# The gate products of the last 256 tokens, the place of their down products, and the operand order of the experts' up products

**Profiler page.** One profiled execution on the slowest core, in us unless ns is written; L12 is line 12 of the kernel. 1 busy time (PEld: TensorE's weight loads), 2 busy tenths in 40 slices (PEclk: granted clock), 3 DMA queues, 4 the chain that ended last, 5 costly groups with the idle time before them and its releaser, 6 DMA issues. The chain is left out here.

```text
span 1365.1 us, 29743 instructions
## 1 busy us (share of the span) xinstructions
PE 1213.3 (89%) x10525; PEld 848.5 (62%) x10526; DVE 850.2 (62%) x1501; ACT 633.8 (46%) x1171; POOL 514.5 (38%) x713
## 2 busy tenths in 40 slices
PE   1356879989999899999899999999999999999997
PEld 0246766767766667766667777777755555555554
DVE  6977989988998888988989984311512222222221
ACT  4555576676676576776676755434011111001110
POOL 2346647547537536366476450100011111111110
PEclk9766769999999999999999999999999999999999
DMA  3812212211312111222131200000585210001000
GB/s 94 248 36 54 54 36 54 53 48 37 83 37 58 46 48 37 75 44 65 24 78 30 60 13 22 10 12 12 197 309 210 95 60 30 31 27 33 20 15 1
DMA packets 124754, 85.16 MB, mean 62 GB/s; under 512 B 86056, under 2 KB 118902, under 8 KB 124240
## 3 DMA queue, kind: packets, MB, share of 16 engines
q1 hardware_dynamic: 120656, 74.00, 19.3%
q0 software_dynamic: 3968, 9.45, 2.1%
HBM read 70.63 MB, written 10.81 MB: 60 GB/s over the span
## 5 line engine op out<-in xcount | busy, mean ns | idle before, releaser
L1026 PE MATMUL ph<-xT,w_in_sb 128*128 128x256 f32 x1152 | 275.3, 387 | 0.3 <-DVE gT L1255 0.3
L1009 PE MATMUL acc<-w_out_sb,gT 128*128 128x392 f32 x768 | 274.4, 495 | 0.0
L1206 DVE TENSOR_TENSOR feat<-feat,decay 96x1536 f32<-96x1536 f32 x112 | 205.3, 1833 | 51.9 <-PE sc L935 47.4
L1026 PEld LDWEIGHTS ph<-xT,w_in_sb 128*128 128x128 f32 x1152 | 212.5, 191 | 32.8 <-issue 0.7
L1536 ACT ACTIVATE hid<-p 128x512 f32<-128x512 f32 x62 | 37.0, 597 | 337.0 <-PE pht L1594 248.0
L1009 PEld LDWEIGHTS acc<-w_out_sb,gT 128*128 128x128 f32 x768 | 140.9, 190 | 77.2
L1584 PE MATMUL p<-ring,xgT 128*128 x372 | 169.9, 593 | 2.2 <-DVE xgT L1716 1.3
L1605 PE MATMUL po<-ring,hidT 128*128 x496 | 165.2, 486 | 0.7 <-DVE hidT L1723 0.7
L389 POOL TENSOR_TENSOR scan<-total 128x64 f32<-128x64 f32 (+4 forms) x105 | 76.0, 723 | 232.6 <-ACT total L685 220.8
L609 POOL COPY attn<-near 32x384 f32<-32x384 f32 x64 | 92.5, 1445 | 146.4 <-DVE near L1212 143.6
L1605 PEld LDWEIGHTS po<-ring,hidT 128*128 128x128 f32 x496 | 91.9, 190 | 58.9 <-issue 1.4
(11 more groups left out here) (196 smaller groups left out, 2044.2 us busy)
## 6 DMA issues: line engine op xcount, KB each, us to landing
ring<-in_moe_w SPq DMA_DIRECT2D x16, 1536.0 KB, 13.1
ra<-in_a_re SPq DMA_DIRECT2D x32, 144.0 KB, 2.9
ra<-in_a_im SPq DMA_DIRECT2D x32, 144.0 KB, 3.0
rq<-in_q SPq DMA_DIRECT2D x32, 144.0 KB, 3.0
rk<-in_k SPq DMA_DIRECT2D x32, 144.0 KB, 3.0
rows<-in_q SPq DMA_DIRECT2D x64, 72.0 KB, 2.2
rows<-in_k SPq DMA_DIRECT2D x64, 72.0 KB, 2.3
vt<-in_v SPq DMA_DIRECT2D x64, 72.0 KB, 2.2
```

Of the source, the lines that this page charges most:

```text
L1009: mm = pe.matmul(acc[t][:, 0:DM + NE], gT[:, par, f2 * TP + t * P:f2 * TP + (t + 1) * P], w_out_sb[:, 2 * j + f2, :], start=(j == 0 and f2 ...
L1026: mm = pe.matmul(ph[par][:, f2 * TP:(f2 + 1) * TP], w_in_sb[:, kk, (2 * j + f2) * P:(2 * j + f2 + 1) * P], xT[:, kk, p * TP:(p + 1) * TP], ...
L1206: nc.vector.tensor_mul(both, both, factor).then_inc(updated, 1)
```

**Old kernel.**

| what | before |
|---|---|
| time, median of 3 | 1368.51 us |
| profiled execution: its time, its span | 1366.9 us, 1365.1 us |
| PE busy | 1213.3 us, 89% |
| DVE, ACT, POOL busy | 850.2, 633.8, 514.5 us |
| mean granted TensorE clock | 0.956 of full speed |
| attention with dense layer, up to | about 871 us |
| dense groups alone (the tail) | about 871 to 967 us |
| routing | about 967 to 997 us |
| experts | about 997 us to the end |

**Task.**

```python
# 1: linear attention with complex decay, 4 batches x 8 heads x 768 positions x 48
S = a_n[t] * S + outer(k[t], v[t]);  y[t] = real(q[t] @ S)
x = y as [3072 tokens, 384]
# 2: dense layer, w_in [384, 2048], w_out [2048, 384]
h = x @ w_in
g = maximum(h, 0) + log1p(exp(-abs(h)))
x2 = g @ w_out
# 3: mixture of 8 experts, each w1 [384, 1024], w2 [1024, 384]; one expert for each token
logits = x2 @ w_gate + modality_bias[modality_id]
e = argmax(logits);  gate = softmax(logits)[e]
out = gate * (maximum(x2 @ w1[e], 0) @ w2[e])
```

**Change tried.**

- The `tail` moves out of the first block: the barrier now stands between the attention and the last 17 groups, which run at the head of the second block.
- For the last piece (groups 88 to 95) the softplus results are all kept. PE first makes only the 8 gate columns (`gates`), and ACT copies these logits; the 384-wide down products (`late`) come two between the last gates, two before the routing's counting product, and four before its placing product, in the place of two runs of identity products. ACT stores these rows' `x2` after the routing's `Exp`.
- An expert's up product takes 128x128 blocks of `w1` as stationary operand and the tokens as moving one, so the hidden rows come out transposed; their transposes and the copies behind them are gone. For each step ACT and DVE copy one half of `w1` each from the ring to one of two fixed buffers (`put_w1`).
- The ring of expert weights holds 5 experts instead of 6 and shares its room with the dense layer's tensors and some of the attention's. One expert is loaded ahead of the first gathers instead of two.

```diff
--- before.py
+++ after.py
...
-RING = 6
+RING = 5
+EXPERT = KD * FE + KE * DM
+DENSE_WORDS = KD * FF + FF // P * (DM + NE) + KD * S + 8 * TP
...
+LAST_PIECE = B * PB - 1
+FIRST_LAST = LAST_PIECE * FG
+FIRST_TAIL = (B - 1) * PB * FG + FG - LAG
...
+def dense_take_x2(act, d, m, gates=True):
+
+    wait(act, d.x2_out, m * 32 + 16)
+    act.wait_ge(d.g_used, (m + 1) * FG + FREE)
+    for t in range(2):
+        copy = act.activation(d.x2_sb[:, t, :], d.acc[t][:, 0:DM], ACT.Copy)
+        if gates:
+            copy = act.activation(d.logits[:, bass.ds(m * (2 * NE) + t * NE, NE)], d.acc[t][:, DM:DM + NE], ACT.Copy)
+        copy.then_inc(d.x2_ready, 1)
...
+def dense_down(pe, d, n, j, par, m, halves=(0, 1), kept=False):
+
+    if 0 in halves:
+        pe.wait_ge(d.g_ready, n + 1 + FREE)
+        if j == 0:
+            wait(pe, d.x2_ready, m * 2 + FREE)
+    wide = DM if kept else DM + NE
+    g = d.last_gT[:, j, :] if kept else d.gT[:, par, :]
+    for f2 in halves:
+        for t in range(2):
+            mm = pe.matmul(d.acc[t][:, 0:wide], g[:, f2 * TP + t * P:f2 * TP + (t + 1) * P],
+                           d.w_out_sb[:, 2 * j + f2, 0:wide], start=(j == 0 and f2 == 0),
+                           stop=(j == FG - 1 and f2 == 1))
+    if 1 in halves:
+        mm.then_inc(d.g_used, 1)
...
+def finish_route_and_experts(nc, w1, w2, x2_dram, out, d):
...
-        ring1 = sb("ring1", [P, RING, KD, FE])
-        ring2 = sb("ring2", [P, RING, KE, DM])
+        ident, logits, token_bias, x2_out = d.ident, d.logits, d.token_bias, d.x2_out
+        ring1 = d.ring[:, :, 0:KD * FE].rearrange("p e (k f) -> p e k f", k=KD)
+        ring2 = d.ring[:, :, KD * FE:EXPERT].rearrange("p e (k f) -> p e k f", k=KE)
...
-        at_row = sb("at_row", [P, NT, P])
+        step_w1 = [sb(f"step_w1_{i}", [P, KD, FE]) for i in range(2)]
+        at_row = step_w1[1][:, :, :].rearrange("p k (n r) -> p (k n) r", r=P)
...
-        hid = sb("hid", [P, FE])
-        hidT = sb("hidT", [P, FE])
+        hidT = [sb(f"hidT{i}", [P, FE]) for i in range(2)]
...
+        def put_w1(eng, copy, i, s, x):
+
+            place = eng.value_load(which_i[0:1, bass.ds(i, 1)], min_val=0, max_val=RING - 1)
+            need = eng.value_load(loads_i[0:1, bass.ds(i, 1)], min_val=1, max_val=NE)
+            eng.wait_ge(loaded, need)
+            wait(eng, up_done, i * 2 + x - 3)
+            half = slice(x * 512, (x + 1) * 512)
+            copy(step_w1[s][:, :, half], ring1[:, bass.ds(place, 1), :, half].rearrange("p o k f -> p (o k) f")
+                 ).then_inc(w1_put[x], 1)
...
-            for e in range(2):
+            sp.wait_ge(d.small_in, 32)
+            load(0)
+            for m in range(LAST_PIECE - PB + 1, LAST_PIECE + 1):
+                dense_store(sp, d, x2_dram, m)
+            say_loaded(0)
+            sp.wait_ge(gathered[1], 16)
+            for e in range(1, RING):
                 load(e)
-            for e in range(2):
-                say_loaded(e)
-            sp.wait_ge(gathered[1], 16)
-            for e in range(2, RING):
-                load(e)
-            for e in range(2, RING):
+            for e in range(1, RING):
                 say_loaded(e)
...
+            for n in range(FIRST_TAIL, FIRST_LAST + FG):
+                if n % FG == 2:
+                    dense_take_x2(act, d, n // FG - 1)
+                dense_soft(act, d, n, n % 2)
+            act.wait_ge(gates_done, 1)
+            for t in range(2):
+                at = (2 * LAST_PIECE + t) * NE
+                act.activation(logits[:, at:at + NE], po[t][:, 0:NE], ACT.Copy).then_inc(gates_taken, 1)
             act.wait_ge(rstep, 3)
             act.activation(t2[:, :], t1[:, :], ACT.Exp).then_inc(exped, 1)
 
-            def relus(i):
+            def copy(out, in_):
+                return act.activation(out, in_, ACT.Copy)
+
+            def relus(i, s, more=True):
                 for x in range(2):
                     act.wait_ge(up_done, i * 2 + x + 1)
                     if x == 0:
-                        wait(act, h_turned, i * 2)
-                    act.activation(hid[:, x * 512:(x + 1) * 512], p1[x][:, :], ACT.Relu).then_inc(relu_done, 1)
-
-            relus(0)
-            with act.Fori(1, STEPS) as i:
-                relus(i)
+                        wait(act, step_done, i)
+                    act.activation(hidT[s][:, x * 512:(x + 1) * 512], p1[x][:, :], ACT.Relu).then_inc(relu_done, 1)
+                    if x == 0 and more:
+                        put_w1(act, copy, i + 2, s, 0)
+
+            dense_take_x2(act, d, LAST_PIECE, False)
+            act.wait_ge(plan_ready, 1)
+            put_w1(act, copy, 0, 0, 0)
+            act.wait_ge(placed, 1)
+            put_w1(act, copy, 1, 1, 0)
+            relus(0, 0)
+            with act.Fori(0, (STEPS - 3) // 2) as ip:
+                for s in range(2):
+                    relus(ip * 2 + s + 1, 1 - s)
+            relus(STEPS - 2, 1, False)
+            relus(STEPS - 1, 0, False)
...
+            def gates(n):
+
+                pe.wait_ge(d.g_ready, n + 1 + FREE)
+                j = n - FIRST_LAST
+                for f2 in range(2):
+                    for t in range(2):
+                        mm = pe.matmul(po[t][:, 0:NE], d.last_gT[:, j, f2 * TP + t * P:f2 * TP + (t + 1) * P],
+                                       d.w_out_sb[:, 2 * j + f2, DM:DM + NE], start=(j == 0 and f2 == 0),
+                                       stop=(j == FG - 1 and f2 == 1))
+                if j == FG - 1:
+                    mm.then_inc(gates_done, 1)
+
+            def late(j):
+                dense_down(pe, d, FIRST_LAST + j, j, None, LAST_PIECE, kept=True)
+
+            for n in range(FIRST_TAIL, FIRST_LAST + FG):
+                dense_up(pe, d, n, n % FG, n % 2, n // FG % PB, B * UB * 80 if n % FG == 0 else None)
+                if n - 2 < FIRST_LAST:
+                    dense_down(pe, d, n - 2, (n - 2) % FG, n % 2, (n - 2) // FG)
+                else:
+                    gates(n - 2)
+            late(0)
+            gates(FIRST_LAST + FG - 2)
+            late(1)
+            gates(FIRST_LAST + FG - 1)
+            late(2)
+            late(3)
             pe.sem_inc(step_done, 1)
-            keep_warm(24)
             pe.wait_ge(made, 9)
             pe.wait_ge(chosen_ready, 1)
             flat = chosen[:, :, :].rearrange("p e n -> p (e n)")
             pe.matmul(pc[:, 0:NE * NT], earlier[:, :], flat, start=True, stop=True)
             pe.matmul(pc[:, 256:256 + NE * NT], ones[:, :], flat, start=True, stop=True).then_inc(counted, 1)
-            keep_warm(38)
+            for j in range(4, FG):
+                late(j)
             pe.wait_ge(worth_ready, 2)
...
             def up(i, s, x):
 
-                place = pe.value_load(which_i[0:1, bass.ds(i, 1)], min_val=0, max_val=RING - 1)
                 if x == 0:
-                    need = pe.value_load(loads_i[0:1, bass.ds(i, 1)], min_val=1, max_val=NE)
-                    pe.wait_ge(loaded, need)
                     pe.wait_ge(x_taken, i + 1)
+                pe.wait_ge(w1_put[x], i + 1)
                 wait(pe, relu_done, i * 2 + x - 1)
-                for kk in range(KD):
-                    mm = pe.matmul(p1[x][:, :], xgT[s][:, kk * P:(kk + 1) * P],
-                                   ring1[:, bass.ds(place, 1), kk, x * 512:(x + 1) * 512].rearrange("p o f -> p (o f)"),
-                                   start=(kk == 0), stop=(kk == KD - 1))
+                for y in range(4):
+                    f0 = (x * 4 + y) * P
+                    for kk in range(KD):
+                        mm = pe.matmul(p1[x][:, y * P:(y + 1) * P], step_w1[s][:, kk, f0:f0 + P],
+                                       xgT[s][:, kk * P:(kk + 1) * P], start=(kk == 0), stop=(kk == KD - 1))
                 mm.then_inc(up_done, 1)
-
-            def turn_h(i):
-                for x in range(2):
-                    pe.wait_ge(relu_done, i * 2 + x + 1)
-                    wait(pe, h_taken, i * 2 + x - 1)
-                    for y in range(4):
-                        mm = pe.transpose(pht[x][:, y * P:(y + 1) * P],
-                                          hid[:, x * 512 + y * P:x * 512 + (y + 1) * P], ident[:, :])
-                    mm.then_inc(h_turned, 1)
...
-                        pe.wait_ge(h_taken, i * 2 + kk // 4 + 1)
-                    mm = pe.matmul(po[s][:, 0:DM], hidT[:, kk * P:(kk + 1) * P],
+                        pe.wait_ge(relu_done, i * 2 + kk // 4 + 1)
+                    mm = pe.matmul(po[s][:, 0:DM], hidT[s][:, kk * P:(kk + 1) * P],
...
             def step(i, s, k):
 
                 up(i + 1, 1 - s, 0)
-                turn_h(i)
                 up(i + 1, 1 - s, 1)
                 turn_x(i + 2, s, k)
                 down(i, s)
...
+            for g in range(FIRST_TAIL - 1, FIRST_LAST + FG):
+                dense_softplus(dve, nc, d, g, g % 2, None if g < FIRST_LAST else d.last_gT[:, g - FIRST_LAST, :])
```

(181 more changed lines are left out.)

82 lines of the change are left out of this document (16 added, 66 removed).

**Outcome.** Run time went down by 0.67%.

The changed kernel takes 1360.78 us (median of 7 runs, 1355.9 to 1364.37) against 1369.43 us of the kernel before on the same chip: a ratio of 0.9933, 95% interval 0.9915 to 0.9951. It is 8.65 us or 0.7% faster, about a third of the 25 us that the forecast adds up to, and the time lies above the forecast's range.

The account below looks back on a forecast made before the run. PE was taken to bound the kernel in all three places touched; 18 us (expert steps), 6.5 (routing) and 1 (end) sum to about 25 us, so 1343 us, between 1332 and 1358; faster by over 0.5% with 0.87.

Parts of the forecast that it names:

- the expert steps: Up product's 48 records take about 5.5 us where halves and transposes took 6.04: 0.57 us less a step, 18 us in 31.
- the routing: Around the routing: 8.5 us earlier, 3.5 us charged for the barrier, 0.6 us more for four late products; net 6.5 us.
- the end: End of the kernel, without exposed transposes: gives 1 us.
- the sentence that the copies of `w1` run on DVE and ACT: Expert steps: the copies of w1 run on DVE and ACT, busy for 22 and 10 us of 100 in this stage.
- The prediction's way to a slower time: Weight copies or 48 short matmuls hold PE up: at 0.15 us a record, 1.2 us more each step, about 1397 us; slower 0.06.
- Gates and late products: Routing: 21 us of down records leave; 7.4 us gates and 5.1 us late products enter; four late products lose 0.6 us.
- The moved barrier: Its 2.1 us idle leaves the routing but returns behind the attention, where PE waits for other engines: charged 3.5 us.

**Why the prediction was wrong.**

The prediction was 1343 us, made of 18 us in the expert steps, 6.5 us around the routing and 1 us at the end; measured were 1360.78 us. Almost the whole miss is one wait that the sum did not hold.

**Main cause: PE waits 15.28 us for the second expert's weights in step 1, and the half clock behind it (0.54 of full speed granted over the next 5.19 us) costs about 2.5 us.** ACT copies that expert's weights for step 2 between its two ReLUs of step 0, and step 1's up product needs the second of these ReLUs. With the second expert loaded ahead of the routing, and nothing else altered but the order of SP's stores around that load, the kernel took 1342.82 us, 18 us less than the changed kernel, and the wait was gone. Four things in the diff meet here. One expert is loaded ahead of the gathers instead of two. SP issues eight transfers (to 1017.6 us) before it may say that the second expert is there; reported right behind its own load, ahead of the other loads, PE's wait was 4.09 us. The copy into the fixed buffers asks for the weights long before PE does: ACT stood at it from 998.6 us, and where nothing held PE up it began step 2's up product at 1011.4 us. And on ACT this copy stands ahead of the ReLU that PE needs next: with both ReLUs made before the copy, the wait was 6.59 us. That a ScalarE queue does not let a later instruction pass is what the Trainium skill says (TensorE: Matmul & The Clock Gate, "Architectural detail: the array is 16× 32×32, not 1× 128×128": "ACT/DVE are strict FIFO"). The trace agrees: that ReLU ran at 1019.2 us, though the product it takes was done by 1000.6 us.

**The step that failed** is the sentence that the copies of `w1` run on DVE and ACT, which are busy for 22 and 10 us of 100. It asked whether the engines had room, and they had: in steady steps PE never idles, with ACT at 25 and DVE at 23 of 100. It did not ask what the copies wait for, and the line of the diff that loads one expert instead of two was not priced at all. The prediction's way to a slower time did name the copies, but as a cost in each step; it was one wait in one step. Loading one expert ahead makes such a wait without any copy: the kernel before, with that alone altered, waited 10.15 us and took 1380.33 us, though ten transfers stood ahead of the message there, not eight. With eight an estimated 3 us would have been left (the eighth was issued 2.7 us after PE was free), so the length of 15.28 us in the changed kernel needs the copy that asks early and stands ahead of a ReLU.

**Expert steps: right, a little small.** Forecast were 0.57 us less a step, from 0.114 us a record with a fresh weight load each. Measured were 5.36 us for 48 records, 0.112 us each, and 10.85 us a step against 11.52: 0.67 us less, 21 us in 31 steps. The stage from the first up product to the end fell by 4.05 us in the profiles; with 15.28 and 2.5 us taken out, by 21.8 us, where 19 were forecast with the end. The kernel with the second expert loaded ahead of the routing shows the same without that sum: 346.3 us for this stretch, 21.8 less than the 368.06 before.

**Gates and late products: right.** The forecast was 8.5 us ahead of the counting and 0.6 us lost behind it, 7.9 us. With the second expert loaded ahead of the routing and the last piece's down products put back there whole, the stretch from the second dense group behind the attention to the first expert up product took 8.85 us more, and the time was 8.7 us longer (1351.49 us). The gate records were cheaper than priced: 8 in 0.79 us by the chain, 0.099 us each instead of 0.115. The Trainium skill (TensorE: Matmul & The Clock Gate, "LDWEIGHTS (loading the stationary operand)") gives a weight load as about its columns over 1.2 in ns, by which 107 ns is an estimate for 128. The 0.099 us of a record that streams only 8 columns lies a little under it, so the trace agrees, within 8%, that such records cost about their weight load.

**The moved barrier: too cheap.** I charged 3.5 us; it costs 4.35 us of idle PE and 2.9 us in the next dense group (5.46 us, 2.59 at the full clock by the chain), 7.2 us in all; the profiles of four variants of the kernel give 5.8 to 7.4 us. The last to come to the barrier, as far as the trace shows, is SP: it issues five small transfers of the attention's last result, 3.06 us long, to 878.27 us, and PE starts at 878.96 us. No run tests that these transfers hold the barrier up. In the kernel before, PE went on with dense groups at 872.41 us, and the barrier behind them left 2.1 us idle. SP's row of the changed kernel:

```profile
875.21 3.06 SPq L626 DMA_DIRECT2D ring<-ys  x5
```

Together: 21.8 us in the experts and 8.85 us by the gates, less 17.8 us of wait and half clock and about 5.1 us of barrier, are some 8 us, and the medians differ by 8.65. Without the wait the kernel took 1342.82 us, within 1 us of the forecast, and that is in part luck: the steps with the end and the gates gave 3.7 us more than forecast, while the barrier cost a net 5.1 us where 1.4 were forecast (3.5 less the 2.1 that go), 3.7 us more.

**What to carry to other kernels.**

When work is moved to an engine with room, list what each new instruction waits for and what stands behind it in the same queue; the room says nothing about either. A copy made ahead of its use needs its source that much earlier, so how far ahead the copies run and how many experts are loaded ahead have to be changed together. And where a queue's program issues many large transfers first and reports behind them, no report goes out before the last issue: put the report of the one that is needed first in between.

**What the runs showed of the hardware.**

- After 4.35 or 4.36 us idle at the barrier, the same 12 records took 5.46, 5.46, 5.46, 4.33 and 4.21 us in five executions where 2.75 us is usual; after 2.14 us idle in the kernel before, 48 identity records took 5.60 us, 5.52 without that idle time. Behind the waits of 4.09, 6.59, 10.15 and 15.28 us the next product lost 1.7, 2.6, 2.1 and 2.5 us: the loss did not follow the length of the wait. The 24 records behind the longest took 5.19 us (0.216 each against 0.112) at a granted clock of 0.54, so most of them ran at the lower of the two clock levels, 1.2 instead of 2.4 GHz.
- SP's issue of a 1.5 MB transfer takes 0.4 to 0.5 us at first and up to 8 us when several are under way: the eight issues took 23 us. SP's report, which stands behind them in its program, went out at 1017.6 us, 10.4 us after the weights it speaks of had landed.
- A float32 record of 128 moving columns with a new 128x128 weight block each time keeps a pace of 0.112 us, and 512 columns take 0.43 us, a quarter of which is 0.107: the weight loads are all but hidden down to 128 columns here.
